# Two MoE layers behind packed attention: four tile sections a batch, and a new order on VectorE

## The edit

Tile sections of a batch: before, `m_block` at q = 0, 2, 4, 6, scores at q = 1 (two), scores1 and packed at q = 7. After, from the second batch on, `m_block` stands at q = 1, 3, 5, 7, scores2 follows it at q = 1 and q = 3, scores1 and packed follow it at q = 7, all in `side_tiles`; the transposes of the packed rows move to the next q = 0 and those of the probabilities to q = 6. scores1 has two pieces a batch instead of three. Scores and packed of most batches write banks 6 and 7 (U2 and U3) instead of 4 and 5. On VectorE the two additions follow the first subtraction of a pair at once.

```diff
+    else:
+        lo, hi = (0, BANK - D, S)[t:t + 2]
...
+def round_of(p):
+    if PLAIN <= p <= PF:
+        return p // 2 + 1 if p % 2 == 0 else None
+    return (p + 3) // 2 if p > PF and p % 2 == 1 and (p + 3) // 2 < ROUNDS else None
+
+def turns_at(b):
+    return 6 if b else 5
...
     def s2_bank(w):
-        return 2 if w == 1 else 6 if w == 3 else SIDE
+        return 2 if w == 1 else 6 if w >= 3 else SIDE
...
     def pk_bank(n):
-        return SIDE + n % 2
+        return (SIDE if n < 6 else 6) + n % 2
...
+            def side_tiles(p):
+
+                b, q = divmod(p, PF)
+                if p == PF:
+                    pe.wait_ge(g_done, 4 * p + 4)
+                    packed_t(2 * b + 2)
+                    packed_t(2 * b + 3)
+                if round_of(p) and p % 2 == 1:
+                    m_block(round_of(p))
+                if q in (1, 3) and 1 <= b < B - 1:
+                    pe.wait_ge(g_done, 4 * p + 4)
+                    scores2(2 * b + 2 + q // 2)
+                if q == 7 and 1 <= b < B - 2:
+                    pe.wait_ge(g_done, 4 * p + 4)
                     if b + 3 < B:
                         scores1(b + 3, 0)
                     packed(2 * b + 4)
...
                 side(p)
                 second_d(a + 1, 0)
+                side_tiles(p)
                 second_d(a + 1, 1)
                 side_late(p)
...
             def move_p1(p):
...
+                b, q = divmod(p - 1, PF)
+                if q in (1, 3) and 1 <= b < B - 1:
+                    act.wait_ge(turn2_done, 2 * b + 2 + q // 2)
+                    if q == 1 and b + 2 < B:
+                        act.wait_ge(s1_out, s1_copied(b + 2) + 2)
...
+                if q == 7 and b + 2 < B:
+                    act.wait_ge(pn_done, 2 * b + 6)
+                    if b + 3 < B:
+                        act.wait_ge(s1_out, s1_copied(b + 3) + 1)
...
                 tanh_pair(p, 2)
...
+                if 1 <= b < B - 1 and q == 7:
+                    at_high_part(b + 1, 1)
+                    at_high_part(b + 1, 2)
                 tanh_pair(p, 3)
...
                 low_g1(2 * (p - 1))
                 minus_pair(p, 0)
-                low_g1(2 * (p - 1) + 1)
                 add_pair(p)
...
-                for i in range(1, 4):
-                    minus_pair(p, i)
-
-                if b >= 1 and b + 1 < B and q == 1:
-                    turn2(nxt)
+                if 1 <= b < B - 1:
+                    if q in (2, 4):
+                        max2_(nxt + q // 2 - 1)
+                        sub2(nxt + q // 2 - 1)
+                    if q == 6:
+                        sum2_(nxt + 1)
+                    if q == 7:
+                        at_mix_last(b + 1)
+                        at_low_part(b + 1, 0)
+                minus_pair(p, 1)
+                minus_pair(p, 2)
+                low_g1(2 * (p - 1) + 1)
+                minus_pair(p, 3)
...
+                if round_of(p):
+                    m_round_first(round_of(p))
+                if 1 <= b < B - 1 and q in (1, 3):
+                    turn2(nxt + q // 2)
+                if round_of(p):
+                    m_round_last(round_of(p))
```

More of the change, by code:

```diff
@@ L95, in s1_piece @@
         return slice(t * U1, (t + 1) * U1), slice(0, U1)
-    lo, hi = (0, P, P + BANK - U1, S)[t:t + 2]
+    if b == 2:
+        lo, hi = (0, P, P + BANK - U1, S)[t:t + 2]
+    else:
+        lo, hi = (0, BANK - D, S)[t:t + 2]
     at0 = D if t == 0 else U1
@@ L101, in s1_pieces @@
 def s1_pieces(b):
-    return 2 if b < 2 else 3
+    return 3 if b == 2 else 2
 def s1_before(b):
@@ L287, in s1_bank @@
     def s1_bank(b, n, t):
-        return 2 * n + t if b == 0 else 6 * t + n if b == 1 else n + (6 if (b, t) == (2, 2) else SIDE)
+        return 2 * n + t if b == 0 else 6 * t + n if b == 1 else n + (6 if b > 3 or (b, t) in ((2, 2), (3, 1)) else SIDE)
     def s2_bank(w):
-        return 2 if w == 1 else 6 if w == 3 else SIDE
+        return 2 if w == 1 else 6 if w >= 3 else SIDE
     def t1_banks(n):
@@ L297, in pk_bank @@
     def pk_bank(n):
-        return SIDE + n % 2
+        return (SIDE if n < 6 else 6) + n % 2
     def pt_bank(n):
-        return 2 * n if n < 2 else SIDE + n % 2
+        return 2 * n if n < 2 else (6 if n in (4, 5) else SIDE) + n % 2
     sem = nc.alloc_semaphore
@@ L434, in load_k @@
                 for t in range(2):
-                    sp.wait_ge(s1_done, s1_before(b) - (b > 2) * (1 - t))
+                    sp.wait_ge(s1_done, s1_before(b))
                     sp.dma_start(K[:, :, t * U1:(t + 1) * U1], rows[:, :, t * U1:(t + 1) * U1]
@@ L882, in scores2 @@
                 pe.wait_ge(ppc_ready, 2 * b + 2)
-                if 1 <= b < B - 1:
+                if b == 1 or u == 0 and b < B - 1 and b > 1:
                     scores1(b + 1, 1 + u)
@@ L1082, in side @@
                 pe.wait_ge(p5_copied, p - PLAIN + 1)
[L1083 to L1087, removed]
-                    transpose1(2 * b + 4)
-                if q == 7 and b + 2 < B:
+                if round_of(p) and p % 2 == 0:
+                    m_block(round_of(p))
+                if q == 0 and 2 <= b < B - 1:
+                    packed_t(2 * b + 2)
+                    packed_t(2 * b + 3)
+                if q == turns_at(b) and b + 2 < B:
+                    transpose1(2 * b + 4)
+                if b == 0 and q == 7:
+                    scores1(3, 0)
+                    packed(4)
+                    packed(5)
+            def side_tiles(p):
+                b, q = divmod(p, PF)
+                if p == PF:
+                    pe.wait_ge(g_done, 4 * p + 4)
+                    packed_t(2 * b + 2)
+                    packed_t(2 * b + 3)
+                if round_of(p) and p % 2 == 1:
+                    m_block(round_of(p))
+                if q in (1, 3) and 1 <= b < B - 1:
[3 more added lines that the diff above has]
+                    pe.wait_ge(g_done, 4 * p + 4)
                     if b + 3 < B:
@@ L1118, in side_free @@
                     pe.wait_ge(s1_out, s1_copied(2) + 2)
[L1119 to L1125, removed]
+                elif round_of(p):
+                    pe.wait_ge(mb_ready, 4 * (round_of(p) - 2) + 1 + bank - C11)
+                elif q == 0 and 1 <= b < B - 1:
+                    pe.wait_ge(ppc_ready, 2 * b + 4)
+                elif q == turns_at(b) and b + 2 < B:
                     pe.wait_ge(tcopy_done, 2 * b + 5)
-                elif q == 7 and b + 2 < B:
-                    pe.wait_ge(ppc_ready, 2 * b + 6)
+                elif b == 0 and q == 7:
+                    pe.wait_ge(pn_done, 6)
+                    pe.wait_ge(s1_out, s1_copied(3) + 1)
             def pair(p):
@@ L1461, in move_p1 @@
                 wait(act, add_done, 2 * k)
+                b, q = divmod(p - 1, PF)
[3 more added lines that the diff above has]
+                        act.wait_ge(s1_out, s1_copied(b + 2) + 2)
+                if p - 1 == PF:
+                    act.wait_ge(ppc_ready, 2 * b + 4)
+                if q == 7 and b + 2 < B:
+                    act.wait_ge(pn_done, 2 * b + 6)
+                    if b + 3 < B:
+                        act.wait_ge(s1_out, s1_copied(b + 3) + 1)
                 nc.scalar.copy(banks[:, U2B, 0:U1], banks[:, C11, 0:U1]).then_inc(p1_moved, 1)
@@ L1526, in _ @@
                 move_p1(p)
+                if b >= 1 and q == 2:
+                    copy_o(b - 1, 1)
                 high_g1(2 * (p - 1))
@@ L1529, in _ @@
                 tanh_pair(p, 0)
-                high_g1(2 * (p - 1) + 1)
-                copy_p5(p)
+                if b >= 1 and q == 2:
+                    copy_o(b - 1, 2)
+                    copy_p5(p)
+                    copy_o(b - 1, 3)
+                    high_g1(2 * (p - 1) + 1)
+                else:
+                    high_g1(2 * (p - 1) + 1)
+                    copy_p5(p)
                 if 2 * p - 1 < FC:
@@ L1535, in _ @@
                     exp2(2)
[L1536 to L1542, removed]
+                if 1 <= b < B - 2 and q == 4:
+                    exp1(nxt + 2)
                 if b == 0 and q == 7:
                     at_high_part(1, 0)
-                if q % 2 == 1 and (p - 1) // 2 + 1 < ROUNDS and p > PLAIN:
-                    m_sums((p - 1) // 2 + 1, 0)
+                if round_of(p - 1):
+                    m_sums(round_of(p - 1), 0)
                 tanh_pair(p, 1)
                 tanh_pair(p, 2)
-                if q % 2 == 1 and (p - 1) // 2 + 1 < ROUNDS and p > PLAIN:
-                    m_sums((p - 1) // 2 + 1, 1)
+                if round_of(p - 1):
+                    m_sums(round_of(p - 1), 1)
+                if 1 <= b < B - 1 and q == 7:
+                    at_high_part(b + 1, 1)
+                    at_high_part(b + 1, 2)
                 tanh_pair(p, 3)
-                if q % 2 == 0 and p // 2 + 1 < ROUNDS:
-                    m_round(p // 2 + 1)
+                if b >= 1 and q == 1:
+                    copy_o(b - 1, 0)
```

(89 more changed lines are left out.)

## The computation

```python
p_packed = sm_attn(p, k, v)            # 8 batches, 8 heads, 576 tokens, 32 packed rows
out = sm_attn(q, p_packed, p_packed)   # scores2 over the packed rows
x = out.transpose(0, 2, 1, 3).reshape(4608, 512)
h = x @ w_in; g = h - tanh(h); x = g @ w_out              # first MoE, d_ff 2048
h = x @ w_in2; g = s * max(h, 0)**2 + b; y = g @ w_out2   # second MoE
```

## The kernel as it stood

| | |
|---|---|
| median of 3 runs | 1388.55 us (1386.57 to 1388.85) |
| the profiled execution, its span | 1385.45 us, 1383.6 us |
| TensorE, VectorE, ScalarE busy | 99%, 73%, 53% of the span |
| granted TensorE clock | full speed |
| starts of successive matmuls in a pair | 0.13 us (288 columns), 0.23 us (512 columns) |
| pairs q = 0 to 6 of one batch (start to start of P1) | 9.58, 11.11, 9.73, 8.32, 9.58, 9.45, 9.58 us |
| waits of TensorE between 60 and 720 us that the trace names | 2.1 us in 4 places |

### One profiled run, no edit

The page is one execution under the profiler, slowest core; times in us unless marked ns, Lnnn a source line. Parts: engine busy times, 40 slices in busy tenths (PEclk is TensorE's granted clock), DMA queues, the critical chain, the costliest instruction groups (busy, mean ns, idle before and its releaser), DMA issues.

```text
span 1383.6 us, 23247 instructions
## 1 busy us (share of the span) xinstructions
PE 1372.9 (99%) x8232; PEld 1123.6 (81%) x8232; DVE 1007.5 (73%) x1782; ACT 727.8 (53%) x1463; POOL 162.7 (12%) x212
## 2 busy tenths in 40 slices
PE   8999999999999999999999999999999999999999
PEld 6777877778787878788899888888888888888887
DVE  7888878787887879776567557855598457845665
ACT  4776666666666665665322334743365334733354
POOL 1123332223332233000000000000000000000000
PEclk9999999999999999999999999999999999999999
DMA  9879889898889876859789757675577557665355
GB/s 367 278 273 313 272 255 283 271 279 277 258 269 259 277 227 225 284 160 336 261 299 345 268 190 251 220 235 188 194 272 234 194 203 267 204 224 198 101 188 195
DMA packets 133457, 342.30 MB, mean 247 GB/s; under 512 B 27104, under 2 KB 63072, under 8 KB 123360
## 3 DMA queue, kind: packets, MB, share of 16 engines
q1 hardware_dynamic: 133200, 340.24, 74.8%
q10 hardware_dynamic: 144, 0.59, 0.1%
HBM read 277.87 MB, written 62.91 MB: 246 GB/s over the span
## 4 chain that ended last, share of the span: by engine, by line
PE 95%; DVE 2%; DMA 1%; ACT 0%; issue 0%; SPq 0%; DVEq 0%; ACTq 0%
PE banks L375 12%; PE banks L376 11%; PE banks L377 11%; PE banks L1035 7%; PE banks L1070 7%; PE banks L1068 7%; PE banks L1034 7%; PE banks L1036 7%; PE banks L1069 7%; PE banks L1142 4%; PE banks L1144 4%; PE banks L1143 4%; PE banks L873 2%; PE banks L854 1%; PE banks L830 1%; DMA w_out_ring<-w_out_parts_scratch 1%
## 5 line engine op out<-in xcount | busy, mean ns | idle before, releaser
L375 PE MATMUL banks<-g_high,w_out_ring 128*128 128x512 f32 x640 | 259.1, 405 | 0.7 <-DMA w_out_ring<-w_out_parts_scratch 0.7
L376 PE MATMUL banks<-g_low,w_out_ring 128*128 128x512 f32 x640 | 251.6, 393 | 0.0
L377 PE MATMUL banks<-g_high,w_out_ring 128*128 128x512 f32 x640 | 249.8, 390 | 0.0
L1034 PE MATMUL banks<-x_operands_wide,w_in_first 128*128 128x512 f32 x448 | 174.3, 389 | 0.0
L1035 PE MATMUL banks<-x_operands_wide,w_in_first 128*128 128x512 f32 x448 | 174.3, 389 | 0.0
L1036 PE MATMUL banks<-x_operands_wide,w_in_first 128*128 128x512 f32 x448 | 174.3, 389 | 0.0
L1068 PE MATMUL banks<-g_high,w_out_ring 128*128 128x512 f32 x448 | 174.3, 389 | 0.0
L1069 PE MATMUL banks<-g_low,w_out_ring 128*128 128x512 f32 x448 | 174.3, 389 | 0.0
L1070 PE MATMUL banks<-g_high,w_out_ring 128*128 128x512 f32 x448 | 174.3, 389 | 0.0
L375 PEld LDWEIGHTS banks<-g_high,w_out_ring 128*128 128x128 f32 x640 | 120.0, 188 | 48.6 <-issue 31.9
L377 PEld LDWEIGHTS banks<-g_high,w_out_ring 128*128 128x128 f32 x640 | 120.3, 188 | 27.5
(11 more groups left out here) (260 smaller groups left out, 2703.9 us busy)
## 6 DMA issues: line engine op xcount, KB each, us to landing
w_out_ring<-w_out_parts_scratch SPq DMA_DIRECT2D x128, 512.0 KB, 5.1
w_out_ring<-w_out_operands_scratch SPq DMA_DIRECT2D x128, 512.0 KB, 3.7
w_in_ring<-w_in SPq DMA_DIRECT2D x32, 1024.0 KB, 7.9
w_in_first<-w_in_operands_scratch SPq DMA_DIRECT2D x30, 1024.0 KB, 5.0
w_in_first<-w_in_operands_scratch SPq DMA_DIRECT2D x30, 768.0 KB, 4.2
qT<-q_T SPq DMA_DIRECT2D x16, 576.0 KB, 8.1
x1T_scratch<-out_store SPq DMA_DIRECT2D x9, 1024.0 KB, 7.5
v_rows<-v_rows SPq DMA_DIRECT2D x8, 1024.0 KB, 8.0
```

Source lines behind the costliest of these rows:

```text
L375: nc.tensor.matmul(out, high, rhigh, start=first, stop=False)
L376: nc.tensor.matmul(out, high, rlow, start=False, stop=False)
L377: return nc.tensor.matmul(out, low, rhigh, start=False, stop=last)
L1034: nc.tensor.matmul(out, high, xh, start=j in (0, 3) and kp == 0, stop=False, skip_group_check=True)
```

## Expected

TensorE, busy 99% of the span in the first MoE's pairs, was taken as the bound, so only its time counts. 1388.55 - 5.1 - 2.4 + 3.5 gave about 1384.5 us, range 1380 to 1389.

## On the chip

Run time went up by 0.57%.

| | before | changed |
|---|---|---|
| median | 1387.48 us (6 runs) | 1394.23 us (6 runs, 1392.64 to 1398.56) |
| ratio | 1 | 1.0057, 95% interval 1.0045 to 1.0070 |
| the profiled execution, its span | 1385.45, 1383.6 us | 1395.9, 1393.3 us |

The account below looks back on a forecast made before the run.

Parts of the forecast that it names:

- section switches: First MoE, TensorE: going to and from a small-tile section costs 0.3 us; 47 sections become 30, saving 5.1 us.
- The savings: First MoE pairs, TensorE: 5.1 us from 17 fewer sections plus 2.4 us around each batch's second scores section.
- waits and transposes: Second scores section: starts 0.42 us late, next pair loses 0.37 us to transposes; most, 2.4 us over six batches, goes.
- The wait at q = 7: scores1 and packed wait for the pair's last subtraction, 0.7 us behind the m_block's end, five times: 3.5 us lost.
- The way to slower that was named: Banks 6 and 7 free late at q = 7, 1, 3; P1's move waits: 14 us, 1395 us; slower overall 0.13.
- The additions in front: VectorE's two additions right after a pair's first subtraction: P4 showed no wait for them, so no gain by itself.

## Looking back

### Why the prediction was wrong

The forecast was a gain of 4 us (to 1384.5 us), made of 7.5 us saved in section switches and waits and 3.5 us of new waits at q = 7. Measured was a loss of 0.57% (1394.23 against 1387.48 us).

**The main cause.** At q = 7 the new order puts the mixing of the next batch's probabilities, their first low part and the low part of g on VectorE between the pair's additions and its last subtraction, and scores1 and packed on TensorE now wait for that last subtraction; before, they waited for the first. GpSimd's splitting of the second layer's weights, where it falls on this stretch, makes VectorE's operations on two SBUF tiles up to three times as long there (one subtraction of tanh 1.51 us in place of 0.45), and the wait grows from 0.5 us to 3 us. With the mixing and the first low part moved behind the last subtraction at q = 7 alone (and two high parts on ScalarE behind the last tanh), the kernel took 0.9994 of the time before, in place of 1.0057. With GpSimd's operations cut to one column, the changed kernel took 1376.7 us (one run, against 1385.0 us of the kernel before) with its order untouched, and the wait was 0.5 us in every one of five batches.

**The savings: right in sum.** 17 fewer sections (47 before, 30 after, which the traces confirm) at 0.3 us each and 2.4 us of waits and transposes were to save 7.5 us. With GpSimd's work cut in both kernels, the changed one is 4.4 us shorter over batches 1 to 6 and 1.44 us in the last batch (60.79 against 62.23 us), and it still has five waits of 0.5 us; without those the saving is 8.4 us. How it divides between the two terms was not measured. The pairs show it singly (batch 5, before and changed): q = 4 gave up its m_block and went from 9.58 to 8.35 us, q = 2 from 9.73 to 8.35 us, and q = 1, with its two sections made one and an m_block in it, from 11.11 to 10.36 us. What was taken away came back in part elsewhere: q = 3, with an m_block and scores2 taken over, went from 8.31 to 10.04 us with GpSimd's work cut.

**The wait at q = 7: the step that failed.** It was put at 0.7 us, five times, 3.5 us in all. Undisturbed it is 0.51 to 0.55 us, so the order was priced rightly, even a little high, for a VectorE that works alone. In the changed kernel scores1 and packed waited 3.02, 0.51, 1.41, 3.09 and 0.51 us, 8.5 us; after the two long waits the clock took up to 5.1 us more; and the pairs' additions and the next batch's P1 waited 2.2 us more around q = 7 of batches 3 and 6. That is up to 15.8 us in place of 3.5 us, some 12 us more, and it accounts for the 11 us between the forecast gain and the measured loss. The forecast took VectorE's durations and the clock as fixed and did not look at what GpSimd does in that stretch. A sign of it was at hand: in the trace of the kernel before, the subtraction of tanh from a tile in SBUF takes 569 ns on average and the same subtraction from a PSUM bank 454 ns. And the three low parts of the probabilities, of which two were priced at 1.72 us from batch 5, take 2.39 us in all there and 3.88 us in batch 4, where GpSimd is at work.

**The way to slower that was named: the banks, but at the other end.** The forecast named a way to 1395 us, and the time came close to it by chance, since the mechanism was another: the PSUM banks lent to scores and packed would come free too late and hold up the move of P1 in the next pair. The trace shows no wait of TensorE for that move after the long pairs, and between 60 and 720 us a single one, of 0.24 us, behind q = 1 of batch 1. The lent banks matter at the section's start: scores1 waits because the pair's last subtraction still reads one of them.

**The additions in front: a gain, though not against the kernel before.** The forecast said that P4 shows no wait for its additions in the kernel before, so that their new place gains nothing. The reading was not quite right: TensorE's waits there have two for the additions, of 0.73 and 0.38 us.

```profile
PE banks L1142 <- DVE sums L2076: 1.1, 2, 0.7
```

In the new schedule the wait is regular: with the low part of g put back in front of the additions, P4 waited 0.41 us at q = 2 in seven batches. But the time stayed within the intervals (1385.5 against 1384.1 us). At q = 7 that kernel was shorter by 3.7 us over six batches; that this is so because the low part, done earlier, no longer stood between the additions and the last subtraction is likely, but was not tested apart.

**What stays open.** With the mixing and the low part moved behind the last subtraction at q = 7, the kernel was expected at 1379 us and came to 1384.1 us. The mixing, still stretched by GpSimd, then holds the low part of M and with it the next batch's P1 (0.79 us, twice, and 1.11 us). That is 2.7 us; where the rest of the missing 5 us went is not shown. An order that serves both, the mixing at the head of the pair as in the kernel before, or GpSimd's work kept away from q = 7, was not tried, nor was this order with GpSimd's work cut. ScalarE's part of the order was not moved by itself; the trace of the changed kernel has its last tanh done at 410.14 us and the subtraction that uses it at 413.02 us, so VectorE came last.

### What to carry to other kernels

When a wait is moved onto a longer chain of an engine that is "only 73% busy", price that chain with the slowest durations that its operations show anywhere in the trace, not with the typical ones, and look at what the other engines do in the same microseconds. A merge of sections that saves some 1 us a batch on the critical engine is lost by one dependency of 3 us. So keep the operation that releases the critical engine first in its engine's order, and the work that only the next batch needs behind it. If a helper engine runs freely, its phase against the main loop differs from batch to batch, so compare all batches before taking one as the rule.

### What the runs showed of the hardware

GpSimd stretches some of VectorE's operations and not others. At q = 7, with GpSimd at work, two subtractions whose inputs both lie in SBUF took 2.08 us in place of 0.82 (the second alone 1.51 in place of 0.45), the low part of g 1.21 us (1.75 us in batch 1) in place of 0.68, the mixing 0.94 us in place of 0.45; the subtraction that reads a PSUM bank took 0.45 us in both cases. With GpSimd's operations narrow, the subtraction of SBUF tiles averaged 461 ns over the first MoE, against 559 ns in the changed kernel, and the one from PSUM 455 against 453 ns. GpSimd is stretched too: in the kernel before and in the changed one its 128x128 operations took 0.46 us alone and up to 0.98 us beside such work of VectorE. The Trainium skill, GPSIMD Engine Reference, section 1 (Specifications), says that GpSimd's SBUF interfaces are shared with VectorE and that VectorE's instructions with two SBUF inputs contend for them; the trace agrees, by these numbers.

The second level of the loss was the clock: after TensorE had stood for 3.02 us in batch 1 and 3.09 us in batch 4, the granted clock averaged 0.53 and 0.61, and 0.83 and 0.75, over the next two stretches of 4 us, a part of each at 1.2 GHz. packed, 1.32 us long in batch 2, took 2.25 us in batch 4. So such a wait cost more than its own length.
